# Two chunks merged into one wide layer-1 item, and attention begun every 25 places

**Trace summary.** The page is one execution under the profiler, slowest core; times in us unless marked ns, Lnnn a source line. Parts: engine busy times, 40 slices in busy tenths (PEclk is TensorE's granted clock), DMA queues, the critical chain, the costliest instruction groups (busy, mean ns, idle before and its releaser), DMA issues.

```text
span 574.3 us, 13916 instructions
## 1 busy us (share of the span) xinstructions
PE 553.8 (96%) x5966; PEld 488.5 (85%) x5966; DVE 300.8 (52%) x557; ACT 234.5 (41%) x509; POOL 102.4 (18%) x132
## 2 busy tenths in 40 slices
PE   7889999999999999999999999999999999999997
PEld 7787898898989888988899998888888888888886
DVE  6989777946693769368634676312232212312211
ACT  2562864364345535552753565211232221321122
POOL 5945221540252036104300000000000000000000
PEclk9889999999999999999999999999999999999999
DMA  7562360121102110210005600000001000010001
GB/s 209 185 188 69 100 155 1 36 62 35 33 4 62 35 35 2 65 33 4 2 8 229 266 2 1 0 1 0 1 0 56 1 1 0 2 55 1 0 1 55
DMA packets 10621, 28.64 MB, mean 50 GB/s; under 512 B 1760, under 2 KB 4672, under 8 KB 9792
## 3 DMA queue, kind: packets, MB, share of 16 engines
q1 hardware_dynamic: 10160, 27.17, 15.0%
q10 hardware_dynamic: 400, 0.58, 0.4%
HBM read 24.90 MB, written 2.36 MB: 47 GB/s over the span
## 4 chain that ended last, share of the span: by engine, by line
PE 79%; DVE 12%; issue 4%; ACT 3%; POOL 1%; DVEq 0%; ACTq 0%; POOLq 0%
PE g_ps L1099 8%; PE v_ps L1099 8%; PE g_ps L1100 8%; PE g_ps L1101 8%; PE v_ps L1101 7%; PE v_ps L1100 7%; PE o_ps L1105 7%; PE o_ps L1100 4%; PE o_ps L1101 4%; PE o_ps L1099 4%; PE o_ps L1106 3%; DVE arena L758 2%; PE g_ps L1142 2%; PE a_ps L976 2%; DVE diag L778 2%
## 5 line engine op out<-in xcount | busy, mean ns | idle before, releaser
L914 DVE TENSOR_TENSOR hid<-v_ps,hid 128x256 f32<-128x256 f32 (+1 forms) x108 | 55.4, 513 | 192.4 <-PE v_ps L1101 172.8
L715 ACT ACTIVATE h_both<-hid 128x256 fp32r<-128x256 f32 (+1 forms) x108 | 52.8, 488 | 172.9 <-DVE hid L914 169.1
L1099 PE MATMUL g_ps<-x_hi,w_hi 128*128 128x256 f32 (+1 forms) x324 | 105.0, 324 | 2.7 <-ACT hid L699 2.1
L1099 PE MATMUL v_ps<-x_hi,w_hi 128*128 128x256 f32 (+1 forms) x324 | 105.2, 325 | 0.0
L1100 PE MATMUL g_ps<-x_lo,w_hi 128*128 128x256 f32 (+1 forms) x324 | 103.1, 318 | 0.0
L1100 PE MATMUL v_ps<-x_lo,w_hi 128*128 128x256 f32 (+1 forms) x324 | 103.0, 318 | 0.0
L1101 PE MATMUL g_ps<-x_hi,w_lo 128*128 128x256 f32 (+1 forms) x324 | 103.0, 318 | 0.0
L1101 PE MATMUL v_ps<-x_hi,w_lo 128*128 128x256 f32 (+1 forms) x324 | 103.0, 318 | 0.0
L699 ACT ACTIVATE hid<-g_ps 128x256 f32<-128x256 f32 (+1 forms) x108 | 49.0, 453 | 123.6 <-PE g_ps L1101 123.2
L523 POOL TENSOR_TENSOR arena<-arena 112x256 f32<-112x256 f32 x82 | 75.3, 931 | 112.8 <-PE a_ps L976 100.2
L924 DVE TENSOR_TENSOR h_both<-hid,h_both 128x256 fp32r<-128x256 f32 (+1 forms) x108 | 59.2, 548 | 46.4 <-ACT h_both L715 46.1
(11 more groups left out here) (97 smaller groups left out, 694.5 us busy)
## 6 DMA issues: line engine op xcount, KB each, us to landing
x<-wts SPq DMA_DIRECT2D x18, 384.0 KB, 3.5
arena<-wts SPq DMA_DIRECT2D x6, 1152.0 KB, 11.8
arena<-w_t SPq DMA_DIRECT2D x6, 448.0 KB, 3.9
arena<-r_t SPq DMA_DIRECT2D x12, 192.0 KB, 3.7
arena<-k_t SPq DMA_DIRECT2D x5, 448.0 KB, 4.9
arena<-v_s SPq DMA_DIRECT2D x5, 384.0 KB, 3.4
out<-x SPq DMA_DIRECT2D x4, 384.0 KB, 3.4
arena<-v_first SPq DMA_DIRECT2D x2, 384.0 KB, 4.3
```

What stands on the lines that cost most here:

```text
L715: nc.scalar.activation(h_part(i, h_hi), hid[:, i % 2, 0:width(n)], ACT.Copy)\
L914: nc.vector.tensor_tensor(both, v_ps[:, 0:width(n)], both, ALU.mult).then_inc(hid_done, 1)
L1099: nc.tensor.matmul(o, w_hi[w][:, f], hi, start=start, stop=False)
```

**Starting point.**

- median of 3 runs: 575.12 us (573.8 to 576.01)
- profiled execution: 576.13 us, span 574.3 us
- granted TensorE clock, mean: 0.994
- TensorE (PE) busy: 553.8 us, 96%
- VectorE (DVE) busy: 300.8 us, 52%
- ScalarE (ACT) busy: 234.5 us, 41%
- GpSimd (POOL) busy: 102.4 us, 18%
- chain that ended last: PE 79%, DVE 12%, issue 4%, ACT 3%, POOL 1%

**Reference program.**

```python
for t in range(S):                       # attention
    cur = einsum('bhd,bhe->bhde', u * k[t], v[t])
    y[t] = einsum('bhd,bhde->bhe', r[t], state + cur)
    state = w[t][..., None] * state + einsum('bhd,bhe->bhde', k[t], v[t])
x = y as (1536 tokens, 384)
xn = x / sqrt(mean(x * x) + 1e-6) * rms_g                    # layer 1
x = (silu(xn @ w_gate) * (xn @ w_val)) @ w_out
out = ((x @ w_a) * (x @ w_b)) @ w_out2                       # layer 2
```

**Modification.** Items 4 and 5 of layer 1 (256 columns each) become one item 4 with 512 columns, which takes three products for the down part in place of two. Item 0 hosts the attention of chunk 1 as before; items 1, 2 and 3 together host chunks 2 to 5, chunk q beginning 25(q - 2) places after the start of item 1. The places 25 and later of a chunk therefore share places with the first ones of the next. The scaling of k for the next chunk ("bonus") moves from place 33 to 24. The split of chunk 5 moves to the last step of item 3, and the split of layer-2 weights to item 4, one step later than before relative to the item.

```diff
-ITEMS = [(0, q, 1) for q in range(NQ)] + [(1, q, 2) for q in range(0, NQ, 2)]
+ITEMS = [(0, q, 1) for q in range(NQ - 2)] + [(0, NQ - 2, 2)] + [(1, q, 2) for q in range(0, NQ, 2)]
+L1 = NQ - 1
 STEADY = dict(diag=(9, None), r_flat=(13, 13), k_token=15, kt_copy=(15, 16), attend=18, evict=(18, 19),
-              sums=(19, 21), s_update=22, mean=22, inverse=23, newton=25, norm=27, split=28, bonus=33)
+              sums=(19, 21), s_update=22, mean=22, inverse=23, newton=25, norm=27, split=28, bonus=24)
-def place_of(n, k):
-
-    return k if n else k - LATER
+PERIOD = 25
+
+
+def hosted(n, s):
+
+    if n == 0:
+        return [(1, s - LATER)]
+    at = (n - 1) * SLOTS + s
+    return [(q, at - PERIOD * (q - 2)) for q in range(2, NQ)
+            if 0 <= at - PERIOD * (q - 2) < SLOTS and at < (L1 - 2) * SLOTS]
 def splits_at(i, first):
...
-    return [NSTEPS + n for n in range(NSTEPS) if (NQ - 1) * NJ + free_step(ORDER2[n]) == i]
+    return [NSTEPS + n for n in range(NSTEPS) if (L1 - 1) * NJ + free_step(ORDER2[n]) + 1 == i]
...
-                if k in range(plan(q)["split"], plan(q)["split"] + KD):
+                if q < NQ - 1 and k in range(plan(q)["split"], plan(q)["split"] + KD):
                     split_x_hi(q, k - plan(q)["split"])
...
-                if n + 1 < NQ:
-                    attention(n + 1, place_of(n, 3 * j))
+                for at in hosted(n, 3 * j):
+                    attention(*at)
                 if n and j == 1:
                     copy_out(n - 1, range(1, KD))
-                if j == NJ - 1 and NQ - 1 <= n < NI - 1:
+                if j == NJ - 1 and L1 - 2 <= n < NI - 1:
                     for k in range(KD):
-                        if n == NQ - 1:
-                            split_half_hi(1, k)
+                        if n == L1 - 2:
+                            split_x_hi(NQ - 1, k)
                         else:
                             split_item_hi(n + 1, k)
...
-                if 0 < n <= NQ and j == 1:
+                if 0 < n < L1 and j == 1:
                     add_out(n - 1, range(1, KD))
...
-                    if n < NQ:
+                    if ITEMS[n][2] == 1:
                         last = two_sums(o_ps[m][:, :], w, f, h_both[:, :, H_SLOT[i][0]], j == 0, j == NJ - 1)
                     else:
                         last = three(o_ps[m][:, 0:width(n)], w, f, h_part(i, h_hi), h_part(i, h_lo),
                                      j == 0, j == NJ - 1)
```

More of the change, by code:

```diff
@@ L338, in x_split_n @@
         def x_split_n(n, k):
-            return KD * (n + (n >= NQ)) + k + 1
+            layer, q, wide = ITEMS[n]
+            return KD * (NQ + n - L1 if layer else q + wide - 1) + k + 1
         def item_cols(n):
@@ L478, in _ @@
                   .then_inc(raw2_in[t], 16)
-            for n in range(NQ, NI - 1):
+            for n in range(L1, NI - 1):
                 sp.wait_ge(o_copied, KD * (n + 1))
@@ L554, in split_hi @@
                     for mat, j in weight_step(t):
-                        act.wait_ge((gate_done, val_done, out_done)[mat], step_n(NQ - 1, j))
+                        act.wait_ge((gate_done, val_done, out_done)[mat], step_n(L1 - 1, j))
                 dst, _, src = weight_parts(n)
@@ L656, in split_x_hi @@
                 nc.scalar.activation(x_hi[:, q % 2, k], xr[:, k], ACT.Copy).then_inc(xhi_done, 1)
[L658 to L664, removed]
             def split_item_hi(n, k):
@@ L669, in split_item_hi @@
                     act.wait_ge(val_done, step_n(n - 1, NJ - 1))
-                    act.wait_ge(o_copied, KD * (ITEMS[n][1] + ITEMS[n][2]))
+                    act.wait_ge(o_copied, KD * min(L1, ITEMS[n][1] + ITEMS[n][2]))
                 nc.scalar.activation(x_hi[:, :, k], x2[:, k, item_cols(n)].rearrange("p (a t) -> p a t", t=N),
@@ L681, in copy_out @@
                     nc.scalar.activation(x2[:, m, item_cols(n)], o_ps[m][:, 0:width(n)], ACT.Copy)\
-                      .then_inc(half_copied if n < NQ else o_copied, 1)
+                      .then_inc(half_copied if ITEMS[n][2] == 1 else o_copied, 1)
             act.dma_start(ucol[:], u_col).then_inc(u_in, 16)
@@ L716, in step @@
                   .then_inc(hhi_done, 1)
-                if n + 1 < NQ:
-                    attention(n + 1, place_of(n, 3 * j + 1))
-                    attention(n + 1, place_of(n, 3 * j + 2))
+                for at in hosted(n, 3 * j + 1) + hosted(n, 3 * j + 2):
+                    attention(*at)
                 if n and j == 0:
                     copy_out(n - 1, (0,))
-                if n == NQ - 1 and NJ - KD - 2 <= j < NJ - 2:
-                    split_half_hi(0, j - NJ + KD + 2)
                 for s in splits_at(i, FIRST_HI):
@@ L872, in attention @@
                     last.then_inc(xn_done, 1)
-                if k in range(plan(q)["split"], plan(q)["split"] + KD):
+                if q < NQ - 1 and k in range(plan(q)["split"], plan(q)["split"] + KD):
                     split_x_lo(q, k - plan(q)["split"])
             def split_x_lo(q, k):
-                dve.wait_ge(xhi_done, x_split_n(q, k))
+                dve.wait_ge(xhi_done, KD * q + k + 1)
                 nc.vector.tensor_tensor(x_lo[:, q % 2, k], xr[:, k], x_hi[:, q % 2, k].bitcast(F32),
                                         ALU.subtract).then_inc(xlo_done, 1)
[L881 to L885, removed]
             def split_item_lo(n, k):
@@ L914, in step @@
                 nc.vector.tensor_tensor(both, v_ps[:, 0:width(n)], both, ALU.mult).then_inc(hid_done, 1)
-                if j == NJ - 1 and NQ - 1 <= n < NI - 1:
+                if j == NJ - 1 and L1 - 2 <= n < NI - 1:
                     for k in range(KD):
-                        if n == NQ - 1:
-                            split_half_lo(1, k)
+                        if n == L1 - 2:
+                            split_x_lo(NQ - 1, k)
                         else:
                             split_item_lo(n + 1, k)
-                if n + 1 < NQ:
-                    attention(n + 1, place_of(n, 3 * j + 1))
+                for at in hosted(n, 3 * j + 1):
+                    attention(*at)
                 dve.wait_ge(hhi_done, i + 1)
@@ L925, in step @@
                   .then_inc(hlo_done, 1)
-                if n + 1 < NQ:
-                    attention(n + 1, place_of(n, 3 * j + 2))
-                if 0 < n <= NQ and j == 0:
+                for at in hosted(n, 3 * j + 2):
+                    attention(*at)
+                if 0 < n < L1 and j == 0:
                     add_out(n - 1, (0,))
-                if n == NQ - 1 and NJ - KD - 2 <= j < NJ - 2:
-                    split_half_lo(0, j - NJ + KD + 2)
                 for s in splits_at(i, FIRST_LO):
@@ L1133, in weights @@
             def weights(n, j, kind):
-                if n in (0, NQ):
+                if n in (0, L1):
                     s = 3 * (j // 2) + (2 if kind == "down" else j % 2)
```

**Forecast.** TensorE was taken to bound the stretch; 575.1 us less 3.7 us saved by the wide item plus 7.5 us of overlap gave 578.9, stated as 578.6 us, range 572.0 to 584.0.

**After the run.** The edit cost 2.5% of the run time.

| | before | after |
|---|---|---|
| median | 575.57 us (573.8 to 576.17, 4 runs) | 589.99 us (588.68 to 591.94, 4 runs) |
| ratio, 95% interval | | 1.0251 (1.0223 to 1.0279) |
| profiled execution, span | 576.13, 574.3 us | 591.94, 590.2 us |

What follows compares the result with a forecast made beforehand.

Steps and rivals of the forecast that it cites:

- The saving of 3.7 us from the wide item: Layer 1, TensorE: two last narrow items become one wide; twelve steps at 0.31 us each save 3.7 us.
- VectorE's overlap, put at 7.5 us: Tails of about 3.9 us beside the next chunk's levels: 2 to 3 us reach TensorE at each of three overlaps.
- the term for ScalarE's scaling of k: Next chunk's scaling, one place before its first user beside two table loads, may add some tenths each time.
- The strongest way to the other side: TensorE paces the levels, VectorE's small gaps absorb the tail, stalls under 1 us: about 572 us; faster given 0.2.

**Why the prediction was wrong.**

The direction was right (slower was the likeliest case) and the size was not: 578.6 us were forecast, with 584.0 as the upper end, and 589.99 us measured. The prediction added a saving of 3.7 us and a cost of 7.5 us to 575.1 us; that is 578.9 us, and 578.6 is no rounding of it.

- **The saving of 3.7 us from the wide item was right.** Its step takes 6.12 us where two narrow ones took 6.44 us, and from its start on the kernel is 4.0 us shorter than the kernel before for the same steps.
- **VectorE's overlap, put at 7.5 us for three chunks whose last operations (the tail) share places with the first ones of the next, was right in kind and somewhat large.** With the scaling of k out of the way, cutting the tail's VectorE operations to a few columns took 5.7 us off (584.0 to 578.3 us; 4.8 us by the ratios to the kernel before, give or take 2 us), and the same cut took nothing off the kernel before (576.3 against 575.8 us). A small part is order: with the root's refinement put behind the next chunk's first level, 584.0 became 581.6 us (1.7 us less by the ratios), with 11.8 us of waits in place of 12.6 and the granted clock at 1.00 throughout.
- **The step that failed is the term for ScalarE's scaling of k, "some tenths each time", which never entered the sum.** It is the largest single cause of the measured outcome. TensorE stood idle before the first product of the next chunk for 3.4, 2.0 and 2.5 us, 7.9 us together where the kernel before had no such wait. With the scaling alone moved ahead of the mean and the root, to place 21 of the chunk instead of 24, these waits were gone and the time fell from 590.0 to 584.0 us (7.2 us by the ratios). The error was to count the operation as a little work on a free engine. It stands last in a chain on ScalarE, and one place later TensorE needs it. At the first seam the chain is the mean read by VectorE, the inverse root, a table load of 1.28 us, the gate activation, then the scaling of 1.69 us; at the other two it is the root's table load, the root and the scaling. The table loads were named and not added up along this path. Put one place before its user in the kernel before, where no table load stands near, the scaling cost 2.3 us.
- **The clock was left out.** Around the idle times the granted clock of 10 us stretches fell to 0.66 and 0.69. Products of ones in the waits held it at 1.00 at the first two seams, and the time fell by 2.3 us by the medians, 3.3 us by the ratios and 4.2 us between the two profiled executions.
- **Idle time and clock together account for the loss.** Between the first product of item 1 and the first product behind the last hosted attention, 176.6 us were due (215.2 us before, less twelve narrow steps of 3.22 us). The table gives, for the profiled executions, that time, what it has over 176.6 us, TensorE's waits over 0.2 us less the 4.8 us of the kernel before, and the lost clock: an estimate, each stretch's length times what its granted clock lacks to 1.00, as 30 x 0.11 + 30 x 0.06 + 25 x 0.12 + 30 x 0.01 for the kernel after. Places are the positions of the attention's operations in the chunk's schedule.

| kernel | between the marks | over 176.6 | waits, increase | lost clock, estimate |
|---|---|---|---|---|
| after | 196.3 us | 19.7 us | 12.6 us | 8.4 us |
| products of ones in the waits | 191.0 us | 14.4 us | 12.9 us (7.2 us filled) | 1.8 us |
| scaling at place 21 | 188.2 us | 11.6 us | 7.8 us | 3.6 us |
| and refinement one place later | 184.3 us | 7.7 us | 7.0 us | 0 |

The last two columns add up to the column before them within 1.5 us in each row. So about 8 us of what the kernel after lost is lost clock, and moving the scaling took away 4.8 us of waiting and about as much lost clock. These are single executions, and the kernel after's was its slowest.

- **What stays open.** With the scaling and the refinement moved the kernel takes 581.6 us, 5.5 us over the kernel before. Its trace still shows 7.4 us of waits for masked copies and 2.3 us for the sums of two halves, which the prediction did not expect to cost anything, and VectorE idle for 2.18 us behind the gate activation that the table load delays. Putting the half sums first in their step moved waits from them to the masked copies and left the time as it was (583.9 against 584.0 us). With the scaling moved and the tail cut short the kernel took 578.3 us, where the saving alone would give about 572 us; what the rest comes from was not tested. A kernel without the root's table loads at the seam was not tried, nor was one with the old period and the wide item.

The strongest way to the other side was that VectorE's small gaps take the tail in and its stalls stay under 1 us. The runs with the tail cut short refute it: about 5 us came off where it shares places with the levels.

**What to carry to other kernels.**

When work is moved closer to its first user, add up the whole chain in front of it on its in-order engine, waits and table loads included, from the event that releases it to the user; its own duration says little. In this kernel, overlapping two stages of a software pipeline joined their critical chains at the seam, where all engines were partly idle; look there first. An order change that only renames a wait (10.1 us against 10.2 us here) points to a cause further up the chain or to the load of the engine waited for. Where TensorE waits for 2 to 3 us, look at the granted clock around the wait as well, and compare it between profiled executions: a profile's clock set against a median of other executions gave 2.3 us here, and profile against profile 4.2 us.

**What the runs showed of the hardware.**

- Lost clock cost nearly its full share here. Over three stretches of 25 to 30 us a granted clock of 0.89, 0.94 and 0.88 is 8.1 us of lost clock (an estimate: length times what is lacking to 1.00), and with products of ones in TensorE's waits 0.07 of the last stretch, 1.8 us, was left. Between the same two marks the profiled executions took 196.3 and 191.0 us, 5.3 us less for 6.3 us of clock.
- The clock fell around waits of TensorE of 2.0 to 3.4 us. With 12.6 us of waits in pieces of up to 3.1 us it was 0.94, 1.00 and 0.93 at the three seams, and with 11.8 us in pieces of at most 1.3 us it was 1.00 at all three.
- The same products cost more in narrow shapes: a step of 27 products of 512 columns takes 6.12 us, 0.227 us for each, and two steps with mostly 256-column products 6.44 us. The narrow products follow each other at 0.120 us, so two of them take 0.013 us more than a wide one (2 x 0.120 - 0.227).
- An ACT_TABLE_LOAD took 1.28 us, and where the activation behind it had nothing else to wait for it began 0.01 to 0.02 us after its end (140.00, 189.03 and 236.29 us).
